# The residual of the last stage read in 32x32 blocks, transposed and added by VectorE

### What does this kernel compute?

```python
def _moe2_ref(x, w_in, g_ln, w_sg, b_sg, w_out) -> np.ndarray:
    h = x @ w_in
    ...  # tanh form of gelu
    u, v = (h[..., :d_ff // 2], h[..., d_ff // 2:])
    mu = np.mean(v, axis=-1, keepdims=True)
    var = np.mean((v - mu) ** 2, axis=-1, keepdims=True)
    v_n = (v - mu) / np.sqrt(var + 1e-06) * g_ln
    v_s = np.einsum('ts,bsd->btd', w_sg, v_n) + b_sg[None, :, None]
    gated = u * v_s
    return (x + gated @ w_out).astype(np.float32)
```

### What does the change do?

The residual is read a second time from DRAM, in blocks of 32x32, laid down so that a transpose of 32x32 blocks on VectorE gives a tile of 128 rows and 512 channels. Three buffers take the blocks, five output buffers take the transposed tiles. VectorE adds the output product to them, and they are stored. `x2_raw` becomes one buffer, whose next load waits for the low part of x2 of the batch before. The identity matmuls, the tail load and the evacuation on ScalarE go.

```diff
+XB = 32
+NO = NJ
+NXT = 3
...
+    x2T_rows = nc.dram_tensor("x2T_scratch", [D, NT], F32, kind="Internal").ap()
+    x2T_dram = x2T_rows.rearrange("(c p) n -> p c n", p=P)
+    x2T_blocks = x2T_rows.rearrange("(b j) n -> j b n", j=XB)
...
@@ SyncE
             def load_x2(p, par):
                 t = (2 * p + par) * S
-                sp.dma_start(x2_raw[par][:, :, 0:S], x2T_dram[:, :, bass.ds(t, S)]).then_inc(s_x2l[par], 16)
+                if not isinstance(p, int) or p > 0:
+                    sp.wait_ge(s_x2lo, 2 * p + par - 1)
+                elif par:
+                    sp.wait_ge(s_x2lof, 1)
+                sp.dma_start(x2_raw[:, :, 0:S], x2T_dram[:, :, bass.ds(t, S)]).then_inc(s_x2l[par], 16)
...
+            def load_x2_blocks(p, par, i):
+                j = OB[par] + i
+                if i >= NXT:
+                    sp.wait_ge(s_xtt, NCP * p + j - NXT + 1)
+                elif i == 0 and not (isinstance(p, int) and p == 0 and par == 0):
+                    sp.wait_ge(s_xtt, NCP * p + OB[par])
+                for a in range(P // XB):
+                    t = (2 * p + par) * S + i * P + XB * a
+                    if i == JM:
+                        t = (2 * p + a // 2) * S + SM + XB * (a % 2)
+                    sp.dma_start(xt_in[i % NXT][XB * a:XB * (a + 1), :].rearrange("p (b i) -> p b i", i=XB),
+                                 x2T_blocks[:, :, bass.ds(t, XB)]).then_inc(s_xt[i], 16)
...
+            def next_batch(p, par, q_, qpar):
+                load_first_blocks(p, par)       # tiles 0 to 2
+                store_out(q_, qpar)
+                stack_tail(p, par)
+                load_other_blocks(p, par)       # tiles 3 and 4
+
+            next_batch(0, 1, 0, 0)
             with sp.Fori(0, B // 2 - 1) as i:
                 load_x2(i + 1, 0)
-                store_out(i, 1)
-                stack_tail(i + 1, 0)
-                load_x2_tail(i + 1)
+                next_batch(i + 1, 0, i, 1)
                 load_x2(i + 1, 1)
-                store_out(i + 1, 0)
-                stack_tail(i + 1, 1)
+                next_batch(i + 1, 1, i + 1, 0)
...
@@ ScalarE
-            def evacuate(p, par):
-                for j in range(OB[par], OB[par + 1]):
-                    act.wait_ge(s_omm, NCP * p + j + 1)
-                    if j >= 2:
-                        act.wait_ge(s_ost[j % 2], 16 * (stores(j % 2) * p + j // 2))
-                    nc.scalar.activation(o_st[j % 2][:], ps[:, 2 + j % 2], ACT.Copy).then_inc(s_oev, 1)
...
@@ VectorE
+            def x2_transposed(p, par, first=False):
+                for i in range(batch_tiles(par)):
+                    dve.wait_ge(s_xt[i], 64 * (slot_uses(i, p, par) + 1))
+                    if i < JM and not first:
+                        dve.wait_ge(s_ost[i], 16 * slot_uses(i, p, par))
+                    nc.vector.transpose(o_st[i][:], xt_in[i % NXT][:]).then_inc(s_xtt, 1)
+
+            def evacuate(p, par):
+                for i in range(batch_tiles(par)):
+                    j = OB[par] + i
+                    dve.wait_ge(s_omm, NCP * p + j + 1)
+                    dve.wait_ge(s_xtt, NCP * p + j + 1)
+                    nc.vector.tensor_tensor(o_st[i][:], ps[:, 2 + j % 2], o_st[i][:], ALU.add).then_inc(s_oev, 1)
...
             with dve.Fori(0, B // 2 - 1) as i:
                 v_part(i, 1)
+                evacuate(i, 0)
+                x2_transposed(i, 1)
                 gate(2 * i + 1, 1)
                 v_part(i + 1, 0)
+                evacuate(i, 1)
+                x2_transposed(i + 1, 0)
+                dve.wait_ge(s_ost[JM], 32 * (i + 1))
                 gate(2 * i + 2, 0)
...
@@ TensorE, out_product
                     if j >= 2:
                         pe.wait_ge(s_oev, NCP * p + j - 1)
                     js = slice(i * P, (i + 1) * P)
-                    if i == JM:
-                        pe.wait_ge(s_x2t, 32 * (p + 1))
-
-                    for c in range(DC):
-                        transpose(ps[:, 2 + j % 2, c * P:(c + 1) * P], x2_raw[par][:, c, js] if i < JM else x2_tail[:, c, :], c == 0)
                     for c in range(DC):
                         if i == 0:
                             pe.wait_ge(s_galo, DC * (2 * p + par) + c + 1)
                         ins = product(ps[:, 2 + j % 2], [ga_hi[:, c, js], ga_lo[:, c, js]], [wo_hi[:, c, :], wo_lo[:, c, :]],
-                                      False, c == DC - 1)
+                                      c == 0, c == DC - 1)
                     ins.then_inc(s_omm, 1)
```

More of the change, by code:

```diff
@@ L82, in build @@
     hT_dram = nc.dram_tensor("hT_scratch", [P, FC, NT], F32, kind="Internal").ap()
-    x2T_dram = nc.dram_tensor("x2T_scratch", [P, DC, NT], F32, kind="Internal").ap()
+    x2T_rows = nc.dram_tensor("x2T_scratch", [D, NT], F32, kind="Internal").ap()
+    x2T_dram = x2T_rows.rearrange("(c p) n -> p c n", p=P)
+    x2T_blocks = x2T_rows.rearrange("(b j) n -> j b n", j=XB)
     base = [nc.alloc_sbuf_tensor("sbuf_base", [P, 8], F32)]
@@ L173, in build @@
     wo_hi, wo_lo = at("wo_hi", [P, DC, D], F32R, offset=hi_off[2]), at("wo_lo", [P, DC, D], F32R, offset=lo_off[2])
-    x2_raw, x2_hi, x2_lo = [None, None], [None, None], [None, None]
-    o_st = [None, None]
+    x2_hi, x2_lo = [None, None], [None, None]
+    o_st = [None] * NO
     cursor[0] = low + 24576
-    x2_raw[0] = at("x2_raw0", [P, DC, NJ * P], F32)
-    x2_tail = at("x2_tail", [P, DC, P], F32)
+    x2_raw = at("x2_raw", [P, DC, NJ * P], F32)
+    o_st[2] = at("o_st2", [P, D], F32)
     v_act = at("v_act", [P, 3, D], F32)
@@ L207, in build @@
     cursor[0] = hb_off[1]
-    x2_raw[1] = at("x2_raw1", [P, DC, S], F32)
+    xt_in = [at(f"xt_in{i}", [P, D], F32) for i in range(NXT)]
+    o_st[3:] = [at(f"o_st{i}", [P, D], F32) for i in range(3, NO)]
     x2_hi[1] = at("x2_hi1", [P, DC, S], F32R)
@@ L262, in build @@
         s_uact, s_vs, s_ga, s_gahi, s_galo = sem("u_gelu"), sem("gate_ready"), sem("gated_ready"), sem("gated_hi"), sem("gated_lo")
-        s_oev, s_ost = sem("out_evacuated"), [sem(f"out_stored{i}") for i in range(2)]
+        s_oev, s_ost = sem("out_evacuated"), [sem(f"out_stored{i}") for i in range(NO)]
+        s_xt, s_xtt = [sem(f"x2_blocks_loaded{i}") for i in range(NO)], sem("x2_transposed")
         s_wsl, s_wst, s_wsT, s_wshi, s_wslo = sem("w_sg_loaded"), sem("w_sg_pad"), sem("w_sg_transposed"), sem("w_sg_hi"), sem("w_sg_lo")
-        s_x2t, s_bb = sem("x2_tail_loaded"), sem("bias_ready")
+        s_bb = sem("bias_ready")
         s_vt, s_wsb = sem("vn_tail_stacked"), sem("w_sg_tails_joined")
@@ L299, in piece, with batch_tiles, slot_uses @@
             return x[:, 2 * q_:2 * q_ + 2, :]
-        def stores(i):
-            return len(range(i, NCP, 2)) + (i == 0)
+        def batch_tiles(par):
+            return (JM, NJ)[par]
+        def slot_uses(i, p, par):
+            return 2 * p + par if i < JM else p
         def ws_tile(j, n=S):
@@ L464, in load_x2, with load_first_blocks, load_other_blocks @@
                 t = (2 * p + par) * S
-                sp.dma_start(x2_raw[par][:, :, 0:S], x2T_dram[:, :, bass.ds(t, S)]).then_inc(s_x2l[par], 16)
-                if par == 0:
[L467 to L472, removed]
+                if not isinstance(p, int) or p > 0:
[3 more added lines that the diff above has]
+                sp.dma_start(x2_raw[:, :, 0:S], x2T_dram[:, :, bass.ds(t, S)]).then_inc(s_x2l[par], 16)
+                if par == 0:
+                    sp.dma_start(x2_raw[:, :, S:], x2T_dram[:, :, bass.ds(t + S + SM, ST)]).then_inc(s_x2l[0], 16)
+            def load_x2_blocks(p, par, i):
[10 more added lines that the diff above has]
+                                 x2T_blocks[:, :, bass.ds(t, XB)]).then_inc(s_xt[i], 16)
+            def load_first_blocks(p, par):
+                for i in range(NXT):
+                    load_x2_blocks(p, par, i)
+            def load_other_blocks(p, par):
+                for i in range(NXT, batch_tiles(par)):
+                    load_x2_blocks(p, par, i)
             def load_c(n):
@@ L491, in store_out @@
                 o = rows(out, 2 * p + par)
-                for j in range(OB[par], OB[par + 1]):
-                    sp.wait_ge(s_oev, NCP * p + j + 1)
-                    i = j - OB[par]
+                for i in range(batch_tiles(par)):
+                    sp.wait_ge(s_oev, NCP * p + OB[par] + i + 1)
                     if i < JM:
-                        sp.dma_start(o[:, i:SM:JM, :].rearrange("o p n -> p (o n)"), o_st[j % 2][:]).then_inc(s_ost[j % 2], 16)
+                        sp.dma_start(o[:, i:SM:JM, :].rearrange("o p n -> p (o n)"), o_st[i][:]).then_inc(s_ost[i], 16)
                     else:
@@ L500, in store_out @@
                             sp.dma_start(on[:, SM:S, :].rearrange("o p n -> p (o n)"),
-                                         o_st[j % 2][n * ST:(n + 1) * ST]).then_inc(s_ost[j % 2], 16)
+                                         o_st[i][n * ST:(n + 1) * ST]).then_inc(s_ost[i], 16)
```

(41 more changed lines are left out.)

### Where does the old version spend its time?

The page is one execution under the profiler, slowest core; times in us unless marked ns, Lnnn a source line. Parts: engine busy times, 40 slices in busy tenths (PEclk is TensorE's granted clock), DMA queues, the critical chain, the costliest instruction groups (busy, mean ns, idle before and its releaser), DMA issues.

```text
span 1367.0 us, 22208 instructions
## 1 busy us (share of the span) xinstructions
PE 1307.4 (96%) x8590; PEld 1254.3 (92%) x8590; DVE 868.1 (64%) x1228; ACT 541.6 (40%) x892; POOL 97.9 (7%) x107
## 2 busy tenths in 40 slices
PE   5799999999999998999999999999999999999998
PEld 5688999999999988989999999998898998998987
DVE  4977575656565758888888888885642624425322
ACT  4554434444343432455444454535222322223221
POOL 6220000000000000000000000000210210111100
PEclk9999999999999999999999999999999999999999
DMA  9444445454545426736537174441012021120211
GB/s 233 126 139 130 148 132 155 131 165 149 163 131 158 131 96 217 274 124 221 173 104 257 55 271 146 162 154 60 19 60 79 10 77 39 49 77 23 66 39 39
DMA packets 182023, 170.27 MB, mean 125 GB/s; under 512 B 94112, under 2 KB 152496, under 8 KB 181952
## 3 DMA queue, kind: packets, MB, share of 16 engines
q1 hardware_dynamic: 178992, 164.42, 38.1%
q0 software_dynamic: 1600, 4.56, 1.2%
q10 hardware_dynamic: 1360, 0.30, 0.1%
HBM read 101.08 MB, written 66.06 MB: 122 GB/s over the span
## 4 chain that ended last, share of the span: by engine, by line
PE 83%; DVE 8%; ACT 3%; issue 2%; DMA 2%; SPq 1%; POOL 0%; DVEq 0%; ACTq 0%; POOLq 0%
PE ps L1366 24%; PE ps L1368 24%; PE ps L1367 24%; PE ps L1371 3%; PE ps L1395 2%; PE ps L1387 2%; PE ps L1403 1%; DVE w L1008 1%; DMA hT_scratch<-h_st 1%; DVE x_lo L1035 1%; DVE h_st L1059 1%; PE ps L1614 1%; PE ps L1615 1%; DVE y L975 1%; ACT w L702 1%
## 5 line engine op out<-in xcount | busy, mean ns | idle before, releaser
L1366 PE MATMUL ps<-x_hi,w 128*128 128x288 f32 x896 | 273.6, 305 | 26.4 <-DVE h_st L1059 7.5
L1367 PE MATMUL ps<-x_lo,w 128*128 128x288 f32 x896 | 266.3, 297 | 0.0
L1368 PE MATMUL ps<-x_hi,w 128*128 128x288 f32 x896 | 265.9, 297 | 0.0
L1366 PE MATMUL ps<-r_hi,w_hi 128*128 128x384 f32 x672 | 225.0, 335 | 3.0 <-DVE r_lo L1187 1.9
L1368 PE MATMUL ps<-r_hi,w_lo 128*128 128x384 f32 x672 | 224.5, 334 | 0.0
L1367 PE MATMUL ps<-r_lo,w_hi 128*128 128x384 f32 x672 | 224.5, 334 | 0.0
L827 ACT ACTIVATE r_hi<-hb 128x768 fp32r<-128x768 f32 x168 | 142.2, 848 | 169.3 <-PE ps L1368 164.3
L1366 PEld LDWEIGHTS ps<-x_hi,w 128*128 128x128 f32 x896 | 170.1, 190 | 31.8 <-DVE h_st L1061 7.9
L1367 PEld LDWEIGHTS ps<-x_lo,w 128*128 128x128 f32 x896 | 170.5, 190 | 0.0
L1368 PEld LDWEIGHTS ps<-x_hi,w 128*128 128x128 f32 x896 | 170.5, 190 | 0.0
L1329 DVE SCALAR_TENSOR_TENSOR vs<-ps,glcol,bias_bc 128x576 f32<-128x576 f32 x32 | 26.1, 815 | 199.8 <-PE ps L1615 199.5
(11 more groups left out here) (166 smaller groups left out, 2494.9 us busy)
## 6 DMA issues: line engine op xcount, KB each, us to landing
hT_scratch<-h_st SPq DMA_DIRECT2D x64, 576.0 KB, 4.7
hb<-hT_scratch SPq DMA_DIRECT2D x24, 1536.0 KB, 7.2
uT_scratch<-x_raw SPq DMA_DIRECT2D x32, 288.0 KB, 2.3
x_st<-uT_scratch SPq DMA_DIRECT2D x24, 384.0 KB, 3.5
x2T_scratch<-x_st SPq DMA_DIRECT2D x24, 384.0 KB, 6.8
x_raw<-x2T_scratch SPq DMA_DIRECT2D x8, 1152.0 KB, 6.0
k_raw<-in_k SPq DMA_DIRECT2D x64, 128.0 KB, 3.0
v_raw<-in_v SPq DMA_DIRECT2D x32, 256.0 KB, 3.0
```

The source lines that it names most:

```text
L1366: mm(dst, ws[0], xs[0], start=first, stop=False)
L1367: mm(dst, ws[0], xs[1], start=False, stop=False)
L1368: return mm(dst, ws[1], xs[0], start=False, stop=last)
```

### What were the times without the change?

| | |
|---|---|
| time, median of 3 | 1367.83 us (1366.49 to 1370.57) |
| profiled execution's own time | 1368.81 us |
| its span | 1367.0 us, granted clock 0.992 |
| TensorE busy, whole span | 1307.4 us (96%) |
| VectorE busy, whole span | 868.1 us (64%) |
| ScalarE busy, whole span | 541.6 us (40%) |
| GpSimd busy, whole span | 97.9 us (7%) |
| TensorE busy in each 50 us stretch from 1000 to 1300 us | 50.00 us |
| VectorE busy in those stretches | 17.59 to 23.84 us |
| DMA share in those stretches | 0.07 to 0.20 |
| ScalarE, x2 split, high part (median) | 2.3 us |
| GpSimd, x2 split, low part (median) | 5.7 us |
| one pair of batches (loads of x2 at 1104.0 and 1212.6 us) | 108.6 us |

### What was expected?

TensorE was taken to bound the changed stage, busy throughout at full clock. Sum: 1367.8 - 16.5 (transposes) + 4 (evacuation wait) + 4 (late x2) = 1359.3 us; likeliest 1357.5 with part of both waits hidden; range 1350 to 1380.

### Faster or slower?

New time over old: 0.9913, so faster.

| | before | after |
|---|---|---|
| time, median | 1367.69 us (4 runs, 1366.49 to 1370.57) | 1356.34 us (4 runs, 1355.44 to 1356.87) |
| ratio to before | | 0.9913, 95% interval 0.9896 to 0.9930 |
| span of the profiled execution, clock | 1367.0 us, 0.992 | 1355.1 us, 0.993 |
| first u product to the end of TensorE's last matmul | 427.46 us | 415.51 us |
| output product of four tiles | 12.85 us | 11.30 to 11.39 us |

A product's length here is the distance from its first matmul's start to that of the next product in the timeline. The distance from the first u product to the end takes in everything that the change touches, less the turn into the stage; it is far steadier than the span, and is read from one profiled execution of each kernel; a second one of the kernel after gave 414.91 instead of 415.51 us.

The account below looks back on a forecast made before the run.

Parts of the forecast that it names:

- the term for the block loads: Last stage: 128-byte-packet block loads make the next x2 late for the v product; 1 us in half the batches, 4 us.
- Transposes: Output product: identity matmuls leave TensorE's queue, 0.46 us a tile, 16.5 us saved over 36 tiles.
- The third output tile waiting for VectorE: Output product: third tile waits for the first's evacuation, now on VectorE; 0.5 us a batch, 4 us in eight.
- The slow side: Block-load packets delay next x2 by 5 us in each of eight batches, adding 40 us: 1391 us; chance of slower 0.22.

### Why was the prediction right?

The kernel became 11.4 us faster (1367.69 to 1356.34 us). The main cause is that TensorE, which is busy without a gap in the last stage, no longer does 144 transposes of the residual: with them taken out and nothing put in their place, the stretch from the first u product to the end took 17.33 us less. The kernel kept 11.95 us of that. 4.1 us went to a new wait for VectorE at the third output tile of the first seven batches, and 1.3 us to waits in the spatial product. The mechanism was the predicted one in both directions; the term for the block loads was right in kind and wrong in price.

- Transposes, 16.5 us predicted, from 3.22 us between tiles less twelve matmuls at 0.23 us: measured 17.33 us. The term was 5% low because the matmuls stand 0.227 us apart, 2.72 us for twelve, and the rounding was multiplied by twelve and by 36; a tile gives back 0.49 us, not 0.46. The last output product alone gives back less (1.93 us for five tiles), since it then waits longer for the gate just ahead of it. The matmul records of the transposes say 0.27 us each, 39 us in all, and would have been badly wrong: they overlap. The Trainium skill, "TensorE: Matmul & The Clock Gate", Part 4, gives about 275 ns for one 128x128 transpose in a kernel, for bf16; this trace, with float32, has 270 to 276 ns as the record's length, and 0.123 us as what it costs in the queue.
- The third output tile waiting for VectorE, 0.5 us in each of eight batches, 4 us in all, predicted from the end of VectorE's last vn_lo: measured 0.50 us in three of the batches of four tiles, 0.42 in the fourth, and 0.71 to 0.73 us in three of five tiles, 4.1 us together. The last batch has no such wait, because no v part of VectorE stands ahead of it; that the sum came out so close is in part luck. That VectorE's place in line is the cause was shown in three ways: with the first tile emptied ahead of two vn_lo the wait was gone (410.77 us from the first u product to the end, against 415.51), with four PSUM banks it was gone too (410.57), and with the evacuation on VectorE but the transposes kept there was none (427.48 against 427.46 before), because VectorE was then 0.46 us early.
- Block loads and the late x2, 1 us in half the batches, 4 us predicted: measured 1.3 us in one execution and 0.5 us in another, in the three batches that load two tiles of blocks, eight DMAs, right ahead of x2. The way was foreseen in part (loads of tiles 3 and 4, then x2, then the split), but the price was not. 64.6 ns a packet, taken from the mean of packets of some 1.3 KB, was far too high: the added 128-byte packets took about 14 ns of engine time each. What the sum had at nothing is SyncE's own time: about 0.54 us a DMA, 4.35 us for the eight, so that x2 went out 7.2 us after the output product and not some 3 us. With x2 issued ahead of those eight its waits were gone in these batches, and so they were with one load of 2 KB rows in place of each four (414.33 us). And the prediction had the v product waiting for x2; what waited was the spatial product. The late split on GpSimd held up VectorE's first multiply in the gate: 6.26 us, where it had met GpSimd in the kernel before too, had taken 4.63 us, and had held up nothing. Alone it takes 0.76 us.
- The slow side, x2 delayed by 5 us and 5 us lost in each of eight batches, did not come, but it is not far off: with twice the number of block DMAs for the same bytes the kernel took 1372.79 us in its one execution, slower than before (1368.62 to 1370.68 us beside it). x2 then landed 4.8 to 5.8 us late for ScalarE in three batches, and 10.8 us came in after the first u product, not 40: such a delay cost some 3 us a batch, half of it lower clock, and only in those three.
- The single x2 buffer cost nothing that the trace shows: x2 is issued behind the blocks and not kept by that wait.

The forecast of 1357.5 us was 1.2 us above the measured 1356.34. Part of that is luck: the gain was taken 0.8 us too small and the x2 term about 3 us too large, and I took 1.8 us off the sum (1359.3) for waits that would hide, which at the third tile they do not.

What stays open: why the small part of x2 (128 KB) lands in 5.9 to 7.2 us instead of 5.4 to 5.6. It is what makes the spatial wait differ between executions of one kernel (1.26 and about 0.55 us in all): where it landed 0.4 us earlier, ScalarE's wait, the multiply and TensorE's wait were each 0.4 us shorter. Small packets alone do not explain it, since with loads of 2 KB rows it took over 7 us as well. Open too is why the kernel before with the evacuation alone moved to VectorE was 1.85 us slower by its median (1369.50 against 1367.65 us), with nothing longer after the first u product.

### What carries over to other kernels?

When an engine is busy without gaps, what a removed instruction gives back is the distance between starts with and without it, not the length of its record; and since it is multiplied by the number of tiles, its second digit counts. Each piece of work so removed also takes away slack: a consumer that was 0.46 us early at 3.22 us a tile was 0.6 us late at 2.72, and moving one instruction up its queue, or using PSUM banks that lie idle, brought that back. Loads in many small DMAs should be counted in the issuing queue's time, and whatever the next batch needs first should stand ahead of them. A long instruction is not yet a new cost: the multiply that looked like the culprit was long in the kernel before as well, and only the comparison of both traces shows how much of it is new.

### What did the runs show of the hardware that was not expected?

- Small packets were cheap. From 12311 to 67077 packets in 350 us of the stage, the DMA share rose from 14.2% to 28.3%, some 14 ns a packet; from there to 131998 packets, of 64 bytes for the blocks, it rose to 37.8%, some 8 ns for each more. The large transfers landed as fast (x2's large part 5.8 us against 6.1, stores 2.3 against 2.2); the small part of x2 did not (5.9 to 7.2 us against 5.4 to 5.6).
- GpSimd held up VectorE in one kind of pair. A multiply with two inputs in SBUF took 0.76 us alone. Beside GpSimd's subtraction of 5.7 us it ended 0.6 us after GpSimd did, in the kernel before and after: 6.26 us when GpSimd had begun 0.09 us earlier, 4.63 us when it had begun 1.70 us earlier. With that subtraction moved to VectorE it took 0.76 us in the same place. An operation with one input in PSUM took its usual 0.82 us while GpSimd worked (at 1063.89 us of the kernel after, GpSimd from 1062.84). The Trainium skill, "SBUF — State Buffer", section "Who interferes with whom", says that a VectorE instruction with two SBUF inputs contends with a GpSimd instruction that reads SBUF, and that the one that issues first blocks the other; the traces agree for GpSimd first, and have no case of VectorE first. Moving x2's arrival moves the hit: with twice the block DMAs it fell once on a later subtraction of VectorE and twice on the gate's second multiply.
- TensorE's granted clock fell after some waits and not after another of the same length. With twice the block DMAs TensorE, busy without a gap for the 14 us before, stood idle for 1.9 us at the third output tile of three batches. Each time it ran on at full clock for about 1.4 us, then the clock fell to the lower of its two levels (1.2 GHz; 0.86 and 0.68 as means of the next windows), and 512-column matmuls were 0.43 us apart instead of 0.23, for some eight matmuls, 1.6 us lost. After 1.91 us of idle time in the first v product of the kernel that loads x2 first it stayed at 1.00. So a wait of that size can cost nearly as much again in clock; what decides it these runs do not show.
